# Scores of the second batch as three single-pass products of split tiles in place of two-pass fp32 products

## The chip, the cores and the metric

The kernel runs on one core of a Trainium2 chip. The metric is the device time of one execution in microseconds, as the median of three runs.

## The reference

Channel attention over two batches of 6016 tokens and 256 channels is followed by two feed-forward layers; only the first lines bear on the change.

```python
qn = q / (np.linalg.norm(q, axis=1, keepdims=True) + 1e-06)
kn = k / (np.linalg.norm(k, axis=1, keepdims=True) + 1e-06)
s = kn.transpose(0, 2, 1) @ qn / tau          # per batch: 256 x 256, summed over 6016 tokens
a = softmax(s)                                # -max, exp, / (sum + 1e-9)
x = v @ a
h = x @ w_in;  x = (h - np.tanh(h)) @ w_out   # 256 -> 2048 -> 256, 12032 tokens
y = (sigmoid(x @ w_gate) * (x @ w_val)) @ w_out2   # 256 -> 1536 -> 256
```

## The kernel before

The second attention product is folded into the first layer's weights, so that TensorE's main work is the two feed-forward layers. They run in 240 steps ("quads") of up to 512 tokens times two, phase A (hidden, tanh) and phase B (gated) for each batch; a quad of phase A has seven wide products and four down products with two halves each, and each of these 15 is made of three fp32r matmuls (high times high, low times high, high times low part). ScalarE copies the high parts (rounded to fp32r), VectorE subtracts them for the low parts and does the sums between products.

The raw scores of the second batch (k transposed times q, over all tokens, not yet normed) are slipped into phase A of the first batch: 24 groups of two token tiles (the last has one), one behind each of 24 quads, into a PSUM bank of their own. Group g is loaded by DMA, squared by ScalarE (the sums of squares go to GpSimd) at the end of its quad, and multiplied by TensorE at the end of the quad behind it, after `m5(after)` and before `m6` of the next quad. Four fp32 matmuls of 128x128 by 128x256 make a group; each shows as two records in the trace.

Of the kernel before, what the change touches and what calls it, by code (L numbers as in the profile page):

```python
# [17 lines left out]
def attention_moe_kernel(nc, q, k, v_t, tau, w_in, w_out, w_gate, w_val, w2_out, out_t):  # L18
    F32 = mybir.dt.float32
# [6 lines left out]
    P = 128  # L26
# [54 lines left out]
    with ctx:  # L81
        def sem(name):
            return ctx.enter_context(nc.semaphore(name))

        def at(name, shape, dt, offset):
            return nc.alloc_sbuf_tensor_at(name, shape, dt, offset=offset)
# [44 lines left out]

        ATT = W7 + 8 * UNIT7
        qk1_raw = at("qk1_raw", [P, 2, 2, G1, C], F32, ATT)
        qk1_sq = at("qk1_sq", [P, 2, 2, G1, C], F32, ATT + 8192)
        a_t0 = at("a_t0", [P, CK, C], F32, ATT + 16384)
        sq_acc0 = at("sq_acc0", [P, 2, G, C], F32, ATT + 18432)
        sq_acc1 = at("sq_acc1", [P, 2, G1, C], F32, ATT + 24576)
# [47 lines left out]
        wo_hi_done = sem("wo_hi_done")  # L185
        wo_lo_done = sem("wo_lo_done")
        qk1_sq_done = sem("qk1_sq_done")
        qk1_acc_done = sem("qk1_acc_done")
        s1_done = sem("s1_done")
        sums_made = sem("sums_made")  # L190
# [127 lines left out]
        def group_count(g):  # L318
            return 1 if g == GROUPS1 - 1 else G1
# [35 lines left out]
        def _(sp):  # L355
# [53 lines left out]
            def load_qk1(g):  # L409
                if g >= 2:  # L410
                    sp.wait_ge(qk1_sq_done, g - 1)
                    sp.wait_ge(s1_done, g - 1)
                for x in range(2):
                    sp.dma_start(qk1_raw[:, g % 2, x, 0:group_count(g), :],
                                 qk_v[1][x][:, G1 * g:G1 * g + group_count(g), :]).then_inc(qk1_loaded[g % 2], 16)
# [44 lines left out]
        @block.gpsimd  # L460
        def _(pool):
            pool.memset(one[:, :], 1.0).then_inc(one_set, 1)
            pool.memset(ones[0][:, :], 1.0).then_inc(consts_set, 1)
            pool.memset(ident[0][:, :], 0.0).then_inc(consts_set, 1)
            pool.memset(sq_acc0[:, :, :, :], 0.0).then_inc(acc_cleared, 1)
            pool.wait_ge(consts_set, 2)
            pool.affine_select(out=ident[0][:, :], in_=ident[0][:, :], compare_op=ALU.not_equal, fill=1.0, base=0,
                               pattern=[[-1, P]], channel_multiplier=1).then_inc(consts_set, 1)
            pool.memset(sq_acc1[:, :, :, :], 0.0).then_inc(qk1_acc_done, 4)

            def second_consts():

                pool.wait_ge(hi21_done, hidden_before(at_quad[0, "B", 0, 0].s))
                pool.wait_ge(lo21_done, hidden_before(at_quad[0, "B", 0, 0].s))
                pool.memset(ones[1][:, :], 1.0).then_inc(consts_set, 1)
                pool.memset(ident[1][:, :], 0.0).then_inc(consts_set, 1)
                pool.wait_ge(consts_set, 5)
                pool.affine_select(out=ident[1][:, :], in_=ident[1][:, :], compare_op=ALU.not_equal, fill=1.0, base=0,
                                   pattern=[[-1, P]], channel_multiplier=1).then_inc(consts_set, 1)

            def combine7(b, ph, n):

                u = unit(b, ph, n)
                r = w7_raw[:, u % 2]
                if ph == "A":
                    pool.wait_ge(piece_evac, evacs7(u))
                else:
                    pool.wait_ge(w7_loaded[u % 2], loads7(u))
                pool.tensor_tensor(r[:, 4, :], r[:, 0, :], r[:, 1, :], ALU.subtract).then_inc(t_made, 1)  # L489
                pool.tensor_tensor(r[:, 5, :], r[:, 2, :], r[:, 0, :], ALU.subtract).then_inc(t_made, 1)  # L490
                pool.wait_ge(t_made, 4 * u - 2)
                pool.tensor_tensor(r[:, 6, :], r[:, 5, :], r[:, 1, :], ALU.add).then_inc(t_made, 1)
                pool.wait_ge(t_made, 4 * u - 1)
                pool.tensor_tensor(r[:, 7, :], r[:, 3, :], r[:, 6, :], ALU.subtract).then_inc(t_made, 1)

            def lo7(b, ph, n):
                u = unit(b, ph, n)
                pool.wait_ge(w7_hi_done, u + 2)
                w = w7[:, place7(ph, n)]
                for a, z in ((0, 2), (2, 4), (4, 6), (6, 7)):  # L500
                    pool.tensor_tensor(w[:, LO, a:z, :], w7_raw[:, u % 2, 1 + a:1 + z, :],  # L501
                                       w[:, HI, a:z, :].bitcast(F32), ALU.subtract).then_inc(w7_lo_done, 1)

            def wo_lo(b, ph, j):
                u = WO_FIRST[b, ph] + j
                pool.wait_ge(wo_hi_done, u + 1)
                for f in range(2):
                    w = wo[:, place_wo(2 * j + f)]
                    pool.tensor_tensor(w[:, LO, :], wo_raw[:, u % 2, f, :], w[:, HI, :].bitcast(F32), ALU.subtract)\  # L509
                        .then_inc(wo_lo_done, 1)  # L510

            def group_acc(g):
                pool.wait_ge(qk1_sq_done, g + 1)
                pool.wait_ge(qk1_acc_done, 4 * g + 4)
                for x in range(2):
                    for t in range(group_count(g)):
                        tot = sq_acc1[:, x, t, :]
                        pool.tensor_tensor(tot, tot, qk1_sq[:, g % 2, x, t, :], ALU.add)\  # L518
                            .then_inc(qk1_acc_done, 2 // group_count(g))

            wo_lo(0, "A", 0)
            combine7(0, "A", 1)
            wo_lo(0, "A", 1)
            lo7(0, "A", 1)

            for Q in quads:
                for n in units_at(Q):
                    combine7(*n)
                    lo7(*n)
                for n in wo_units_at(Q):  # L530
                    wo_lo(*n)
                g = group_at(quads[Q.s - 1]) if Q.s > 0 else None
                if g is not None:
                    group_acc(g)
                if Q.s == CHAIN[0]:
                    second_consts()
# [3 lines left out]
        def _(pe):  # L540
            def scores(raw, t, m, out, first, last):

                return nc.tensor.matmul(out, raw[:, 1, t, m * P:(m + 1) * P], raw[:, 0, t, :], start=first, stop=last,  # L543
                                        skip_group_check=True)
# [68 lines left out]
                ins.then_inc(piece_done, 1)  # L613

            def group1(g):
                pe.wait_ge(qk1_loaded[g % 2], 32 * (g // 2 + 1))
                if g == 0:
                    pe.wait_ge(piece_evac, 16)
                count = group_count(g)
                for m in range(CK):  # L620
                    for t in range(count):
                        ins = scores(qk1_raw[:, g % 2], t, m, ring[:, 3, m * C:(m + 1) * C], g == m == t == 0,
                                     g == GROUPS1 - 1 and t == count - 1)
                ins.then_inc(s1_done, 1)

            def wide(Q, part, c, out, first):
# [152 lines left out]
        def _(act):  # L779
# [63 lines left out]
            def group_sq(g):  # L843
                count = group_count(g)
                act.wait_ge(qk1_loaded[g % 2], 32 * (g // 2 + 1))
                if g >= 2:
                    act.wait_ge(qk1_acc_done, 4 * g)
                A.activation(qk1_sq[:, g % 2, :, 0:count, :], qk1_raw[:, g % 2, :, 0:count, :], ACT.Square)\  # L848
                 .then_inc(qk1_sq_done, 1)

            def first_hi(part):
# [239 lines left out]
        def _(dve):  # L1091
# [52 lines left out]
            def inverse_sums(b):  # L1144
                dve.wait_ge(exp_done, CK * (b + 1))
                link(V.tensor_scalar(stat[:, 2, :], stat[:, 1, :], 1e-9, None, ALU.add))
                V.reciprocal(stat[:, 2, :], stat[:, 2, :]).then_inc(inv_sum_done, 1)

            def copy_scores():
                dve.wait_ge(s1_done, GROUPS1)  # L1150
                V.tensor_copy(s_sb[:, :, :], ring[:, 3].rearrange("p (m c) -> p m c", m=CK)).then_inc(s_copied, 1)
# [116 lines left out]
            def hidden_quad(Q):  # L1268
                u4(Q)
                tile11(Q)  # L1270
                if Q.q == 0 and Q.g > 0:
                    x_lo(Q.g, 6)
                c22(Q)
                lo11(Q)
                tile12(Q)
                tile22(Q)
                lo12(Q, 1)
                tile21(Q)
                lo22(Q, 2)
                lo21(Q)  # L1280
                n = Q.g + 1
                if Q.q == 1:
                    sum1(n)
                    sum2(n)
                if 2 <= Q.q <= 5:
                    x_lo(n, Q.q - 2)
                if Q.q == 6:
                    sum4(n)
                    sum3(n)
                if Q.q == Q.nq - 1:  # L1290
                    x_lo(n, 4)
                    x_lo(n, 5)
                if Q.s == S_COPY:
                    copy_scores()
# [90 lines left out]
```

## Time and profile before

| | before |
|---|---|
| time, median of 3 runs | 2168.93 us (2168.27 to 2173.4) |
| the profiled execution's own time | 2168.94 us |
| its span in the trace | 2166.8 us |
| TensorE matmul (PE) busy | 2150.8 us, 99% |
| TensorE weight load (PEld) busy | 1808.9 us, 83%, mean of one 188 ns |
| VectorE (DVE) busy | 1412.8 us, 65% |
| ScalarE (ACT) busy | 1300.8 us, 60% |
| chain of work that ended last | PE 98%, DMA 1% |
| matmuls of L543 into `ring` (scores of the second batch) | 188 records, 44.4 us busy |

Records of matmuls overlap, and their ends are modelled, so the pace of TensorE is best read from the distance between starts. The granted clock was 0.998 of full speed.

### The profile page before, as it was taken

What the parts mean: (1) busy time and instruction counts of PE and PEld (TensorE: products, weight loads), DVE (VectorE), ACT (ScalarE), POOL (GpSimd) and SP (SyncE); (2) the same over time, 40 slices, a digit from 0 to 9 for tenths busy, and PEclk for the clock granted to TensorE, in tenths of its full rate; (3) what the DMA queues carried; (4) which work ended last, traced back from release to release, by engine and by line L of the source; (5) the groups of instructions that cost most, each with busy time, mean ns of one, the idle gap of its engine ahead of it and who ended that gap; (6) DMA issues with size and microseconds to landing.
All of it is one profiled execution on the core that took longest, in us unless ns stands there. A gap on an engine that the chain in (4) does not pass through costs nothing.

```text
span 2166.8 us, 27828 instructions
## 1 busy us (share of the span) xinstructions
PE 2150.8 (99%) x9653; PEld 1808.9 (83%) x9653; DVE 1412.8 (65%) x2143; ACT 1300.8 (60%) x2202; POOL 319.5 (15%) x475
## 2 busy tenths in 40 slices
PE   9999999999999999999999999999999999999999
PEld 7788888888988888888898888888898888888888
DVE  5676666666766666666556777777786665566654
ACT  5676666666665565555557666666676555455554
POOL 0432121211670000000044000000067000000000
PEclk9999999999999999999999999999999999999999
DMA  9102212112120010100111101101112001010000
GB/s 312 43 11 68 69 40 69 39 66 71 42 66 15 26 39 0 40 17 21 64 40 52 39 1 39 39 1 37 43 56 66 20 20 39 1 40 27 11 20 18
DMA packets 57821, 93.55 MB, mean 43 GB/s; under 512 B 4433, under 2 KB 32337, under 8 KB 57681
## 3 DMA queue, kind: packets, MB, share of 16 engines
q1 hardware_dynamic: 57680, 91.77, 12.6%
q8 instruction: 77, 1.26, 0.2%
q14 instruction: 64, 0.52, 0.1%
HBM read 67.11 MB, written 24.64 MB: 42 GB/s over the span
## 4 chain that ended last, share of the span: by engine, by line
PE 98%; DMA 1%; DVE 0%; ACT 0%; issue 0%; SPq 0%; DVEq 0%
PE ring L347 51%; PE acc L347 41%; PE acc L543 2%; PE ring L543 2%; PE ring L610 1%; DMA qk_raw<-k 0%; PE acc L610 0%; DMA raw<-x_kept 0%; PE acc L567 0%; DVE work L1214 0%; ACT out_sb L984 0%; PE ring L576 0%; SPq L358 0%; ACT work L922 0%; ACT s_sb L798 0%
## 5 line engine op out<-in xcount | busy, mean ns | idle before, releaser
L347 PE MATMUL ring<-xp,w 128*128 128x512 f32 (+1 forms) x5040 | 1271.3, 387 | 2.3 <-DVE work L1214 2.2
L347 PEld LDWEIGHTS ring<-xp,w 128*128 128x128 f32 x5040 | 945.5, 188 | 182.2 <-DVE work L1214 4.5
L347 PE MATMUL acc<-gp,wo 128*128 128x512 f32 (+1 forms) x4032 | 1032.6, 386 | 1.2 <-DVE gp L1260 0.5
L347 PEld LDWEIGHTS acc<-gp,wo 128*128 128x128 f32 x4032 | 755.9, 188 | 146.2 <-DVE gp L1260 2.8
L1214 DVE TENSOR_TENSOR work<-ring,work 128x512 f32<-128x512 f32 (+1 forms) x240 | 163.3, 680 | 250.7 <-PE ring L347 249.0
L962 ACT ACTIVATE gp<-work 128x512 fp32r<-128x512 f32 (+1 forms) x144 | 89.7, 623 | 321.2 <-DVE work L1240 321.2
L1206 DVE TENSOR_TENSOR ring<-ring,work 128x512 f32<-128x512 f32 (+1 forms) x240 | 165.1, 688 | 163.0 <-PE ring L347 162.3
L1260 DVE TENSOR_TENSOR gp<-work,gp 128x512 fp32r<-128x512 f32 (+1 forms) x240 | 168.4, 702 | 101.2 <-ACT gp L962 91.9
L1265 DVE TENSOR_TENSOR gp<-work,gp 128x512 fp32r<-128x512 f32 (+1 forms) x240 | 164.9, 687 | 102.7 <-ACT gp L970 102.7
L893 ACT ACTIVATE work<-ring 128x512 f32<-128x512 f32 (+1 forms) x240 | 141.1, 588 | 106.8 <-PE ring L347 106.7
L887 ACT ACTIVATE ring<-ring 128x512 f32<-128x512 f32 (+1 forms) x240 | 137.5, 573 | 17.4 <-PE ring L347 1.1
L922 ACT ACTIVATE work<-ring 128x512 f32<-128x512 f32 (+1 forms) x144 | 84.9, 589 | 93.2 <-PE ring L347 92.6
L509 POOL TENSOR_TENSOR wo<-wo_raw,wo 128x256 fp32r<-128x256 f32 x56 | 48.5, 886 | 508.4 <-ACT wo L841 508.4
L501 POOL TENSOR_TENSOR w<-w_raw,w 128x256 fp32r<-128x256 f32 (+1 forms) x156 | 105.0, 705 | 123.3 <-ACT w L828 123.3
L518 POOL TENSOR_TENSOR sq_acc<-sq_acc,qk_sq 128x256 f32<-128x256 f32 x94 | 66.5, 738 | 305.1 <-ACT qk_sq L848 305.1
L1219 DVE TENSOR_TENSOR work<-ring,work 128x512 f32<-128x512 f32 (+1 forms) x96 | 65.3, 681 | 62.6 <-ACT work L899 62.6
L970 ACT ACTIVATE gp<-work 128x512 fp32r<-128x512 f32 (+1 forms) x144 | 89.6, 622 | 25.0 <-DVE work L1246 23.2
L1240 DVE TENSOR_TENSOR work<-ring,work 128x512 f32<-128x512 f32 (+1 forms) x144 | 97.9, 680 | 8.9 <-ACT work L922 1.2
L899 ACT ACTIVATE work<-ring 128x512 f32<-128x512 f32 (+1 forms) x96 | 56.4, 588 | 77.6 <-PE ring L347 77.6
L936 ACT ACTIVATE gp<-work 128x512 fp32r<-128x512 f32 (+1 forms) x96 | 59.9, 624 | 71.7 <-DVE work L1219 71.7
L1246 DVE TENSOR_TENSOR work<-work 128x512 f32<-128x512 f32 (+1 forms) x144 | 99.7, 692 | 0.3
L489 POOL TENSOR_TENSOR w_raw<-w_raw 128x128 f32<-128x128 f32 x39 | 25.1, 643 | 417.2 <-DMA w_raw<-w_val 408.0
(104 smaller groups left out, 1591.1 us busy)
## 6 DMA issues: line engine op xcount, KB each, us to landing
raw<-v_t SPq DMA_DIRECT2D x20, 512.0 KB, 5.1
x_kept<-out_sb SPq DMA_DIRECT2D x20, 512.0 KB, 3.0
raw<-x_kept SPq DMA_DIRECT2D x20, 512.0 KB, 4.9
out_t<-out_sb SPq DMA_DIRECT2D x20, 512.0 KB, 3.0
wo_raw<-w_out SPq DMA_DIRECT2D x28, 256.0 KB, 3.0
qk_raw<-q SPq DMA_DIRECT2D x24, 256.0 KB, 2.7
qk_raw<-k SPq DMA_DIRECT2D x24, 256.0 KB, 3.0
qk_raw<-q SPq DMA_DIRECT2D x15, 384.0 KB, 3.5
```

The lines of the kernel that those rows point to most:

```text
L347: ins = nc.tensor.matmul(out, w[c][a], x[c][d], start=first and n == 0, stop=last and n == len(terms) - 1, skip_group_check=True)
L501: pool.tensor_tensor(w[:, LO, a:z, :], w7_raw[:, u % 2, 1 + a:1 + z, :], w[:, HI, a:z, :].bitcast(F32), ALU.subtract).then_inc(w7_lo_done, 1)
L887: A.activation(y, x, ACT.Copy).then_inc(seeded, 1)
L893: A.activation(work[:, W5, 0:Q.w], banks(Q.s)[1], ACT.Copy).then_inc(m5_kept, 1)
L962: A.activation(gp[:, 1 - Q.q % 2, HI, 0:Q.w], work[:, W12, 0:Q.w], ACT.Copy).then_inc(hi12_done, 1)
L970: A.activation(gp[:, 2 + Q.q % 2, HI, 0:Q.w], work[:, W22, 0:Q.w], ACT.Copy).then_inc(hi22_done, 1)
L1206: V.tensor_tensor(m5_bank, x, work[:, W5, 0:Q.w], ALU.add).then_inc(u4_made, 1)
L1214: V.tensor_tensor(work[:, WH, 0:Q.w], banks(Q.s)[0], work[:, W5, 0:Q.w], ALU.add).then_inc(c22_made, 1)
L1240: V.tensor_tensor(w, banks(Q.s)[1], w, ALU.mult).then_inc(tile12_made, 1)
L1246: V.tensor_tensor(w, work[:, WH, 0:Q.w], w, ALU.mult).then_inc(tile22_made, 1)
L1260: V.tensor_tensor(gp[:, g, LO, 0:Q.w], work[:, W12, 0:Q.w], gp[:, g, HI, 0:Q.w].bitcast(F32), ALU.subtract)\
L1265: V.tensor_tensor(gp[:, g, LO, 0:Q.w], work[:, W22, 0:Q.w], gp[:, g, HI, 0:Q.w].bitcast(F32), ALU.subtract)\
```

## The change

The loaded tiles of q and k are split as the other operands are: ScalarE copies them to `qk1_hi` (fp32r), before it squares them; VectorE subtracts in `group_lo`, which stands in the next quad between `lo12` and `tile21`, and gives `qk1_lo`. TensorE then does each score product as three fp32r matmuls through `products`, twelve matmuls in a group in place of four fp32 ones with two records each. `qk1_sq` and `qk1_lo` have one buffer, `qk1_hi` two.

```diff
-        qk1_sq = at("qk1_sq", [P, 2, 2, G1, C], F32, ATT + 8192)
+        qk1_sq = at("qk1_sq", [P, 2, G1, C], F32, ATT + 8192)
+        qk1_lo = at("qk1_lo", [P, 2, G1, C], F32R, ATT + 12288)
+        qk1_hi = at("qk1_hi", [P, 2, 2, G1, C], F32R, ATT + 16384)
...
             def load_qk1(g):
                 if g >= 2:
                     sp.wait_ge(qk1_sq_done, g - 1)
-                    sp.wait_ge(s1_done, g - 1)
+                    sp.wait_ge(qk1_lo_done, g - 1)
...
             def group1(g):
-                pe.wait_ge(qk1_loaded[g % 2], 32 * (g // 2 + 1))
+                pe.wait_ge(qk1_lo_done, g + 1)
                 if g == 0:
                     pe.wait_ge(piece_evac, 16)
                 count = group_count(g)
+                hi, lo = qk1_hi[:, g % 2], qk1_lo
                 for m in range(CK):
                     for t in range(count):
-                        ins = scores(qk1_raw[:, g % 2], t, m, ring[:, 3, m * C:(m + 1) * C], g == m == t == 0,
-                                     g == GROUPS1 - 1 and t == count - 1)
+                        kw, x = slice(m * P, (m + 1) * P), ring[:, 3, m * C:(m + 1) * C]
+                        ins = products(x, [(hi[:, 1, t, kw], lo[:, 1, t, kw])], [(hi[:, 0, t, :], lo[:, 0, t, :])],
+                                       g == m == t == 0, g == GROUPS1 - 1 and t == count - 1)
                 ins.then_inc(s1_done, 1)
...
                 act.wait_ge(qk1_loaded[g % 2], 32 * (g // 2 + 1))
                 if g >= 2:
-                    act.wait_ge(qk1_acc_done, 4 * g)
-                A.activation(qk1_sq[:, g % 2, :, 0:count, :], qk1_raw[:, g % 2, :, 0:count, :], ACT.Square)\
+                    act.wait_ge(s1_done, g - 1)
+                A.activation(qk1_hi[:, g % 2, :, 0:count, :], qk1_raw[:, g % 2, :, 0:count, :], ACT.Copy)\
+                 .then_inc(qk1_hi_done, 1)
+                if g >= 1:
+                    act.wait_ge(qk1_acc_done, 4 * g + 4)
+                A.activation(qk1_sq[:, :, 0:count, :], qk1_raw[:, g % 2, :, 0:count, :], ACT.Square)\
                  .then_inc(qk1_sq_done, 1)
...
+            def group_lo(g):
+
+                count = group_count(g)
+                dve.wait_ge(qk1_hi_done, g + 1)
+                if g >= 1:
+                    dve.wait_ge(s1_done, g)
+                V.tensor_tensor(qk1_lo[:, :, 0:count, :], qk1_raw[:, g % 2, :, 0:count, :],
+                                qk1_hi[:, g % 2, :, 0:count, :].bitcast(F32), ALU.subtract).then_inc(qk1_lo_done, 1)
...
                 lo12(Q, 1)
+                g = group_at(quads[Q.s - 1]) if Q.s > 0 else None
+                if g is not None:
+                    group_lo(g)
                 tile21(Q)
```

## Rows read from the trace of the kernel before

**Rows 1.** Timeline, weight loads of a score group (start us, us, engine, line, instructions).

```profile
223.28 1.71 PEld L543 LDWEIGHTS ring<-qk_raw 128*128 128x128 f32 x8
225.02 1.33 PEld L347 LDWEIGHTS ring<-xp,w 128*128 128x128 f32 x6
```

**Rows 2.** Timeline, weight loads around the one-column products of L576.

```profile
542.31 0.60 PEld L347 LDWEIGHTS ring<-xp,w 128*128 128x128 f32 x3
542.93 1.96 PEld L576 LDWEIGHTS ring<-one,sq_acc 128*128 128x128 f32 x16
...
544.80 1.12 PEld L347 LDWEIGHTS ring<-xp,w 128*128 128x128 f32 x6
```

**Rows 3.** Timeline, ScalarE and VectorE about the end of a quad with a group.

```profile
224.20 1.05 ACT L848 ACTIVATE qk_sq<-qk_raw 128x1024 f32<-128x1024 f32 x1
...
226.12 0.70 DVE L1206 TENSOR_TENSOR ring<-ring,work 128x512 f32<-128x512 f32 x1 [3.19 <-PE ring L347]
...
226.80 0.60 ACT L899 ACTIVATE work<-ring 128x512 f32<-128x512 f32 x1 [1.56 <-PE ring L347]
```

More of the change, by code:

```diff
@@ L187, in attention_moe_kernel @@
         qk1_sq_done = sem("qk1_sq_done")
+        qk1_hi_done = sem("qk1_hi_done")
+        qk1_lo_done = sem("qk1_lo_done")
         qk1_acc_done = sem("qk1_acc_done")
@@ L517, in group_acc @@
                         tot = sq_acc1[:, x, t, :]
-                        pool.tensor_tensor(tot, tot, qk1_sq[:, g % 2, x, t, :], ALU.add)\
+                        pool.tensor_tensor(tot, tot, qk1_sq[:, x, t, :], ALU.add)\
                             .then_inc(qk1_acc_done, 2 // group_count(g))
```

## The prediction

> TensorE bounds the kernel where the change acts: it is busy without gaps, and every score group stands in its stream. So the sum is TensorE's, unless the new work on ScalarE and VectorE makes it wait.
>
> Removed: eight fp32 passes of 256 columns in a full group. They hold TensorE from 223.28 to 225.02 us, 1.74 us or 0.2175 each [rows 1]; all 188 passes cost about 40.9 us. Added: 282 single-pass matmuls of 256 columns. Their pace stands in no row. The single-pass ones of 512 columns follow each other every 0.228 us [rows 1], those of 448 every 0.207 us, and products of one column with a weight load each every 0.117 us [rows 2]. That last pace is a floor from the weight load. From 448 columns down by 0.417 ns a column (full speed) gives 0.127 us; the slope between the two measured widths gives 0.144 us. I take 0.132 us: 282 times that is 37.2 us, so TensorE gains about 3.7 us, with 0.3 us lost at the upper estimate and 7.9 us gained at the floor.
>
> The split should be hidden. ScalarE gets a copy as large as the square of 1.05 us, and idles 1.56 us before its next tanh; VectorE gets about 1.4 us (twice a 0.70 us operation), and idles 3.19 us at the quad's end [rows 3]. The low part is made some 2 us before TensorE wants it. The delayed VectorE tile holds up the seed of the next quad, by about the same 1.4 us, but that ends still before TensorE comes to it. Of the whole 2169 us all this is small.
>
> The strongest way to the other side: the delayed tile and seed, or the low part, make TensorE wait some 0.3 us in each of 24 groups beyond what it gains, and the kernel takes about 2174 us.
>
> I predict 2165.3 us, with a range of 2161 to 2170.5 us. The chances are 0.2 for faster by over 0.3%, 0.74 for within 0.3%, and 0.06 for slower by over 0.3%.

## The result and the profile after

| | before | after |
|---|---|---|
| time, median of 6 runs | 2169.89 us (2168.27 to 2173.4) | 2163.17 us (2160.39 to 2165.45) |
| ratio | | 0.9966, 95% interval 0.9953 to 0.9979 |
| the profiled execution's own time, span | 2168.94, 2166.8 us | 2162.32, 2160.5 us |
| PE / PEld busy | 2150.8 / 1808.9 us | 2146.6 / 1809.3 us |
| DVE / ACT busy | 1412.8 / 1300.8 us | 1439.0 / 1319.7 us |

The kernel is faster by 6.7 us, 0.34%, with an interval of 0.21% to 0.47%. VectorE and ScalarE have more work, 26 and 19 us, and TensorE has less. From 80 to 2160 us the granted clock is 1.00 in both traces.

The timeline of the kernel after, weight loads around one score group (start us, us, engine, line, instructions; the twelve loads of the group stand singly because their operands alternate):

```profile
223.35 0.64 PEld L351 LDWEIGHTS ring<-xp,w 128*128 128x128 f32 x3
224.03 0.19 PEld L351 LDWEIGHTS ring<-qk_hi 128*128 128x128 f32 x1
224.26 0.19 PEld L351 LDWEIGHTS ring<-qk_hi,qk_lo 128*128 128x128 f32 x1
...
225.33 0.19 PEld L351 LDWEIGHTS ring<-qk_hi,qk_lo 128*128 128x128 f32 x1
225.45 0.19 PEld L351 LDWEIGHTS ring<-qk_lo,qk_hi 128*128 128x128 f32 x1
225.57 1.24 PEld L351 LDWEIGHTS ring<-xp,w 128*128 128x128 f32 x6
226.85 1.32 PEld L351 LDWEIGHTS acc<-gp,wo 128*128 128x128 f32 x6
```

A matmul of the group follows the one before after 0.120 us (225.33 to 225.45 to 225.57). The first load of a group stands 0.23 us ahead of the second, because it is made under the last 512-column matmul of `m5`. From the first load of `m5` to the first load two products behind the group it is 223.35 to 226.85, 3.50 us. Before, the same stretch was

```profile
222.60 0.64 PEld L347 LDWEIGHTS ring<-xp,w 128*128 128x128 f32 x3
...
226.38 1.32 PEld L347 LDWEIGHTS acc<-gp,wo 128*128 128x128 f32 x6
```

3.78 us, with the group between them [rows 1]. That is 0.28 us less in a full group. All 23 full groups of the two traces have these 3.78 and 3.50 us, and the half group behind them has 2.73 and 2.57 us; together 6.6 us. Between the groups nothing changed: from the first load of `m5` ahead of the first group to the first load two products behind the last one it is 338.5 us before and 331.9 us after, 6.6 us less, which is the measured gain. The two ends of that stretch, before:

```profile
186.78 0.64 PEld L347 LDWEIGHTS ring<-xp,w 128*128 128x128 f32 x3
...
525.29 1.32 PEld L347 LDWEIGHTS acc<-gp,wo 128*128 128x128 f32 x6
```

and after:

```profile
188.37 0.64 PEld L351 LDWEIGHTS ring<-xp,w 128*128 128x128 f32 x3
...
520.27 1.32 PEld L351 LDWEIGHTS acc<-gp,wo 128*128 128x128 f32 x6
```

Called "the stretch of the groups" below, it is the sharpest measure of a variant here, since single executions differ ahead of it: in the traces it begins at any time between 186.8 and 192.2 us.

The new work, and what it left of idle time, in the timeline of the kernel after:

```profile
220.97 1.22 DVE L1165 TENSOR_TENSOR qk_lo<-qk_raw,qk_hi 128x1024 fp32r<-128x1024 f32 x1
...
223.36 0.58 ACT L897 ACTIVATE ring<-ring 128x512 f32<-128x512 f32 x1
...
224.95 1.05 ACT L854 ACTIVATE qk_hi<-qk_raw 128x1024 fp32r<-128x1024 f32 x1
...
225.90 1.05 ACT L858 ACTIVATE qk_sq<-qk_raw 128x1024 f32<-128x1024 f32 x1
226.58 0.70 DVE L1225 TENSOR_TENSOR ring<-ring,work 128x512 f32<-128x512 f32 x1 [1.80 <-PE ring L351]
...
227.28 0.60 ACT L909 ACTIVATE work<-ring 128x512 f32<-128x512 f32 x1 [0.33 <-PE ring L351]
```

The low part is done at 222.19 us, 1.8 us before the group's first weight load. The seed of the next quad (L897) ends at 223.94 us, 1.6 us before the loads of `m6` that wait for it. ScalarE's idle time ahead of its tanh went from 1.56 to 0.33 us: 0.95 us went to the second operation (224.95 to 225.90 us), and 0.28 us because TensorE comes earlier. VectorE's idle time ahead of its sum went from 3.19 to 1.80 us [rows 3]. The releaser of both is still TensorE, so neither engine came late.

The waits of TensorE (waited for: us in total, times, longest), before:

```profile
PE acc L543 <- DMA qk_raw<-k: 5.4, 2, 4.2
PE acc L593 <- ACT s_sb L798: 2.9, 1, 2.9
PE ring L347 <- DVE work L1214: 2.2, 4, 1.0
```

and after:

```profile
PE acc L547 <- DMA qk_raw<-k: 4.1, 1, 4.1
PE acc L597 <- ACT s_sb L804: 2.8, 1, 2.8
PE ring L351 <- DVE work L1233: 1.6, 4, 0.6
```

No new wait has come. The first line, at the start of the kernel where the change has no part, differs by 1.3 us in these two executions.

### The profile page after: what moved, and what is told of

Read it like the earlier page. It is cut to its first block, busy times and chain, and to the rows that moved or that the text cites. A ratio compares the mean times of both kernels' runs of the same rounds, so it can differ in the third digit from the quotient of the medians.

```text
span 2160.5 us, 28087 instructions
## 1 busy us (share of the span) xinstructions
PE 2146.6 (99%) x9747; PEld 1809.3 (84%) x9747; DVE 1439.0 (67%) x2167; ACT 1319.7 (61%) x2226; POOL 321.8 (15%) x475
## 4 chain that ended last, share of the span: by engine, by line
PE 99%; DVE 0%; ACT 0%; issue 0%; DMA 0%; SPq 0%; DVEq 0%
PE ring L351 53%; PE acc L351 41%; PE acc L547 2%; PE ring L614 1%; PE acc L614 0%; PE acc L571 0%; DMA qk_raw<-k 0%; DVE work L1233 0%; ACT out_sb L994 0%; PE ring L580 0%; PE acc L597 0%; ACT s_sb L804 0%; DVE s_sb L1141 0%; ACT w_raw L820 0%; DVE s_sb L1148 0%
## 5 line engine op out<-in xcount | busy, mean ns | idle before, releaser
L972 ACT ACTIVATE gp<-work 128x512 fp32r<-128x512 f32 (+1 forms) x144 | 89.7, 623 | 320.7 <-DVE work L1259 320.7
L897 ACT ACTIVATE ring<-ring 128x512 f32<-128x512 f32 (+1 forms) x240 | 137.4, 573 | 16.1 <-PE ring L351 0.7
L980 ACT ACTIVATE gp<-work 128x512 fp32r<-128x512 f32 (+1 forms) x144 | 89.7, 623 | 25.2 <-DVE work L1265 24.2
L946 ACT ACTIVATE gp<-work 128x512 fp32r<-128x512 f32 (+1 forms) x96 | 59.9, 624 | 71.7 <-DVE work L1238 71.7
L967 ACT ACTIVATE gp<-work 128x512 fp32r<-128x512 f32 (+1 forms) x96 | 59.9, 624 | 56.4 <-DVE work L1253 56.4
```

Source lines behind the costliest of these rows:

```text
L897: A.activation(y, x, ACT.Copy).then_inc(seeded, 1)
L972: A.activation(gp[:, 1 - Q.q % 2, HI, 0:Q.w], work[:, W12, 0:Q.w], ACT.Copy).then_inc(hi12_done, 1)
L980: A.activation(gp[:, 2 + Q.q % 2, HI, 0:Q.w], work[:, W22, 0:Q.w], ACT.Copy).then_inc(hi22_done, 1)
```

## The experiments

Each ratio is against runs of the kernel before on the same chip: 2170.52 us for the first four experiments, 2169.99 us for the next four, 2170.35 us for the last two. The changed kernel's 2164.08 us belongs to the first four; from the fifth on, a distance from it crosses chips and is unsure by 1 us or so, so the stretch of the groups in the traces stands beside it.

### The changed kernel again

> The changed kernel unaltered, to have it beside the others on this chip. Theory (the gain is TensorE's: twelve matmuls at about 0.122 us in place of eight at 0.2175 us, 0.28 us less in each full group): 6 to 7 us less than the kernel before, a ratio of 0.997. Rival (part of the 6.7 us is the luck of the runs): under 4 us less.

Measured: 2164.08 us, ratio 0.9970 (0.9958 to 0.9981), 6.4 us less. The stretch of the groups takes 331.9 us again. The gain is no luck of the runs; this is the mark for the others, called "the changed kernel" below.

### The split alone

```diff
-                        ins = products(x, [(hi[:, 1, t, kw], lo[:, 1, t, kw])], [(hi[:, 0, t, :], lo[:, 0, t, :])],
-                                       g == m == t == 0, g == GROUPS1 - 1 and t == count - 1)
+                        ins = scores(qk1_raw[:, g % 2], t, m, x, g == m == t == 0,
+                                     g == GROUPS1 - 1 and t == count - 1)
...
                     sp.wait_ge(qk1_lo_done, g - 1)
+                    sp.wait_ge(s1_done, g - 1)
```

> The high and low tiles are made as in the changed kernel, and TensorE waits for them, but multiplies the loaded tiles with the fp32 products of before; the next load of a tile waits for both. Theory (the split is wholly hidden): the time of the kernel before within 1 us. Rival (the split costs waits that ate a part of TensorE's gain): 2 us or more over the kernel before. Rival (the rearranged loads and buffers bring the gain): 3 us or more under it.

Measured: 2169.95 us, ratio 0.9999 (0.9990 to 1.0008). The stretch of the groups takes 338.5 us, as before. The copy, the subtraction, the single buffers and the moved load cost nothing and bring nothing. Its timeline shows the fp32 group behind the subtraction at its old pace, 226.40 to 228.13 us for eight passes:

```profile
223.33 1.22 DVE L1166 TENSOR_TENSOR qk_lo<-qk_raw,qk_hi 128x1024 fp32r<-128x1024 f32 x1
...
226.40 1.71 PEld L548 LDWEIGHTS ring<-qk_raw 128*128 128x128 f32 x8
...
228.13 1.33 PEld L351 LDWEIGHTS ring<-xp,w 128*128 128x128 f32 x6
```

### The three products without the low part

```diff
-                pe.wait_ge(qk1_lo_done, g + 1)
+                pe.wait_ge(qk1_hi_done, g + 1)
...
-                hi, lo = qk1_hi[:, g % 2], qk1_lo
+                hi = lo = qk1_hi[:, g % 2]
...
-                g = group_at(quads[Q.s - 1]) if Q.s > 0 else None
-                if g is not None:
-                    group_lo(g)
```

> VectorE's low part is left out; TensorE makes the same three products from the high part alone (so the scores take the high part three times). Theory: the time of the changed kernel within 1 us, since TensorE has the same matmuls and never waited for the low part. Rival (the subtraction between lo12 and tile21 delays the seed of the next quad): 2 us or more under the changed kernel.

Measured: 2162.85 us, ratio 0.9966 (0.9952 to 0.9979), 1.2 us under the changed kernel's 2164.08 and 0.3 us under its first 2163.17, with overlapping intervals. This is a little more than the 1 us of the theory against one of the two medians, and not the 2 us of the rival. The traces settle it: the stretch of the groups takes 331.9 us with and without the subtraction, so it is hidden, and the 1.2 us lie elsewhere in the executions.

### Products of half the width

```diff
-                        ins = products(x, [(hi[:, 1, t, kw], lo[:, 1, t, kw])], [(hi[:, 0, t, :], lo[:, 0, t, :])],
-                                       g == m == t == 0, g == GROUPS1 - 1 and t == count - 1)
+                        for n in range(2):
+                            qw = slice(n * P, (n + 1) * P)
+                            ins = products(x[:, qw], [(hi[:, 1, t, kw], lo[:, 1, t, kw])],
+                                           [(hi[:, 0, t, qw], lo[:, 0, t, qw])],
+                                           g == m == t == n == 0, g == GROUPS1 - 1 and t == count - 1)
```

> Each product of 128x256 is made as two of 128x128 beside each other: 564 matmuls of 128 columns in place of 282 of 256. If the pace of 0.122 us is a floor from the weight load (0.117 us for products of one column), each keeps 0.117 to 0.122 us and the kernel takes 564 x 0.12 - 282 x 0.122 = 33 us more than the changed one, 2196 us. If the columns set the pace (256 columns at full clock 0.107 us, plus 0.015), 128 columns take 0.068 us, and the kernel takes only about 4 us more, 2167 us.

Measured: 2192.87 us, ratio 1.0101 (1.0088 to 1.0115), 28.8 us over the changed kernel, which is 564 x 0.111 less 282 x 0.120. The loads of its timeline come 0.111 us apart:

```profile
229.90 0.19 PEld L351 LDWEIGHTS ring<-qk_hi 128*128 128x128 f32 x1
230.01 0.19 PEld L351 LDWEIGHTS ring<-qk_hi,qk_lo 128*128 128x128 f32 x1
230.12 0.19 PEld L351 LDWEIGHTS ring<-qk_lo,qk_hi 128*128 128x128 f32 x1
```

Half the columns save 0.009 us of 0.120 only: a matmul that brings its own 128 columns of weights did not go below about 0.111 us, and the products of 256 columns lie just above that floor. (The Trainium skill, "TensorE: Matmul & The Clock Gate", section "LDWEIGHTS (loading the stationary operand)", gives a weight load P / 1.2 ns; by that formula 128 columns take an estimated 107 ns. The pace of 0.111 us is 4 ns over that; the duration of 188 ns that the profile gives one load does not.)

### One product in place of three

```diff
-                hi, lo = qk1_hi[:, g % 2], qk1_lo
+                hi = qk1_hi[:, g % 2]
...
-                        ins = products(x, [(hi[:, 1, t, kw], lo[:, 1, t, kw])], [(hi[:, 0, t, :], lo[:, 0, t, :])],
-                                       g == m == t == 0, g == GROUPS1 - 1 and t == count - 1)
+                        ins = nc.tensor.matmul(x, hi[:, 1, t, kw], hi[:, 0, t, :], start=g == m == t == 0,
+                                               stop=g == GROUPS1 - 1 and t == count - 1, skip_group_check=True)
...
-                g = group_at(quads[Q.s - 1]) if Q.s > 0 else None
-                if g is not None:
-                    group_lo(g)
```

> One product in place of three: the high parts alone, no low part made, so the scores have the precision of the rounded operands. Theory (TensorE's stream is the time): 188 matmuls less at 0.122 us, 22.9 us less than the changed kernel, about 2140 us. Rival (with so short a group, the seed or the first tanh of the next quad, behind ScalarE's copy and square, hold TensorE up): 2145 us or more.

Measured: 2140.86 us (2140.30 to 2141.45), ratio 0.9866 (0.9852 to 0.9879), 29.1 us under the kernel before on its chip and 23.2 us under the changed kernel on the other. The stretch of the groups takes 309.3 us, 22.6 us less than in the changed kernel: 0.120 us for each of the 188 matmuls. The group of its timeline holds four loads, and the next product comes 0.58 us behind its start:

```profile
220.66 0.64 PEld L351 LDWEIGHTS ring<-xp,w 128*128 128x128 f32 x3
221.34 0.65 PEld L627 LDWEIGHTS ring<-qk_hi 128*128 128x128 f32 x4
...
221.92 1.24 PEld L351 LDWEIGHTS ring<-xp,w 128*128 128x128 f32 x6
...
224.16 0.59 ACT L908 ACTIVATE work<-ring 128x512 f32<-128x512 f32 x1
```

The stretch that took 3.50 us takes 2.54. The tanh (L908) now has no idle time ahead: ScalarE is the late one, but TensorE does not yet wait for it: between the groups its stream takes the same time as before.

### The high copy three times

```diff
                A.activation(qk1_hi[:, g % 2, :, 0:count, :], qk1_raw[:, g % 2, :, 0:count, :], ACT.Copy)\
                  .then_inc(qk1_hi_done, 1)
+                act.wait_ge(qk1_hi_done, 3 * g + 1)
+                A.activation(qk1_hi[:, g % 2, :, 0:count, :], qk1_raw[:, g % 2, :, 0:count, :], ACT.Copy)\
+                 .then_inc(qk1_hi_done, 1)
+                act.wait_ge(qk1_hi_done, 3 * g + 2)
+                A.activation(qk1_hi[:, g % 2, :, 0:count, :], qk1_raw[:, g % 2, :, 0:count, :], ACT.Copy)\
+                 .then_inc(qk1_hi_done, 1)
...
-                dve.wait_ge(qk1_hi_done, g + 1)
+                dve.wait_ge(qk1_hi_done, 3 * g + 3)
```

> ScalarE makes the high copy three times in each group, 2.1 us more of work before the next quad's first tanh, which had 0.33 us of idle time left ahead of it. Theory (that tanh is some 1 us off TensorE's path, counted from the low part of the first tile, done 1.0 us before TensorE loads its weights for it): TensorE waits about 2.1 - 0.3 - 1.0 = 0.8 us a group, in all about 19 us over the changed kernel. Rival (no slack behind the idle time): 1.8 us a group, 42 us. Rival (ScalarE's work is free at this size): within 1 us of the changed kernel.

Measured: 2183.72 us, ratio 1.0064 (1.0051 to 1.0078), 19.6 us over the changed kernel, 0.8 us a group. The stretch of the groups is 19.5 us longer than in the changed kernel, 351.4 us. Its timeline shows the chain: tanh late, tile late, high and low copies late, and the loads of TensorE idle before them (in brackets: us, releaser).

```profile
222.21 0.58 ACT L915 ACTIVATE work<-ring 128x512 f32<-128x512 f32 x1
...
222.82 0.69 DVE L1244 TENSOR_TENSOR work<-ring,work 128x512 f32<-128x512 f32 x1 [2.74 <-ACT work L915]
223.43 0.68 DVE L1239 TENSOR_TENSOR work<-ring,work 128x512 f32<-128x512 f32 x1
...
224.16 0.53 PEld L351 LDWEIGHTS ring<-xp,w 128*128 128x128 f32 x3 [0.47 <-DVE work L1239]
...
225.11 1.24 PEld L351 LDWEIGHTS acc<-gp,wo 128*128 128x128 f32 x6 [0.42 <-DVE gp L1275]
```

Not only the low part of the first tile, as the theory counted, but also VectorE's sum behind the late tile (L1239) releases TensorE; the size was met nonetheless.

### The low part twice

```diff
-                pe.wait_ge(qk1_lo_done, g + 1)
+                pe.wait_ge(qk1_lo_done, 2 * g + 2)
...
                 V.tensor_tensor(qk1_lo[:, :, 0:count, :], qk1_raw[:, g % 2, :, 0:count, :],
                                 qk1_hi[:, g % 2, :, 0:count, :].bitcast(F32), ALU.subtract).then_inc(qk1_lo_done, 1)
+                dve.wait_ge(qk1_lo_done, 2 * g + 1)
+                V.tensor_tensor(qk1_lo[:, :, 0:count, :], qk1_raw[:, g % 2, :, 0:count, :],
+                                qk1_hi[:, g % 2, :, 0:count, :].bitcast(F32), ALU.subtract).then_inc(qk1_lo_done, 1)
```

> VectorE makes the low part twice, 1.22 us more between lo12 and tile21. In the changed kernel it ended its quad's work 1.80 us before TensorE released its next operation, but the seed of the next quad, behind tile21 and a ScalarE copy, ended at 223.94 us, and the weights of m6 were loaded from 225.57 us. Theory: hidden still, within 1 us of the changed kernel. Rival (the seed comes late): 5 us or more over it.

Measured: 2164.38 us, ratio 0.9973 (0.9963 to 0.9983), 0.3 us over the changed kernel, which ran on the other chip; against the kernel before on its own chip 5.6 us less, where the changed kernel had 6.4 and 6.7. It is not wholly hidden: the stretch of the groups takes 333.9 us, 2.0 us more than in the changed kernel. Most of the 23 full groups have the same 3.50 us with their neighbours, but eight have 3.59 to 3.86 us. Among the waits of the weight loads in its trace are the seed of the next quad (L897), as the rival said, with 1.2 us where the changed kernel has 0.2 us, and the low part, which has no such line in the changed kernel:

```profile
PEld ring L351 <- ACT ring L897: 1.2, 5, 0.3
...
PEld ring L351 <- DVE qk_lo L1168: 0.6, 3, 0.2
```

So VectorE's room ahead of the last tiles is a little less than two subtractions.

### The low part at the end of VectorE's quad

```diff
                 lo12(Q, 1)
-                g = group_at(quads[Q.s - 1]) if Q.s > 0 else None
-                if g is not None:
-                    group_lo(g)
                 tile21(Q)
                 lo22(Q, 2)
                 lo21(Q)
+                g = group_at(quads[Q.s - 1]) if Q.s > 0 else None
+                if g is not None:
+                    group_lo(g)
```

> The low part is made behind lo21 in place of before tile21; nothing else is changed. Theory (the place hides it): lo21 ended at 224.2 us less the 1.2 us that it no longer waits, so at 223.0 us, and the subtraction would end at about 224.2 us, when TensorE asks for the group at 224.03 us: 0.2 to 0.5 us of wait in a group, 4 to 12 us over the changed kernel, which spends the gain. Rival (TensorE's queue or other slack absorbs it): within 1 us of the changed kernel.

Measured: 2167.62 us, ratio 0.9987 (0.9979 to 0.9996), 3.5 us over the changed kernel on the other chip, and 2.4 us under the kernel before on its own: over half of the gain is gone. The stretch of the groups takes 337.3 us, 5.4 us more than in the changed kernel, inside the 4 to 12 us of the theory. Its timeline:

```profile
224.57 1.22 DVE L1165 TENSOR_TENSOR qk_lo<-qk_raw,qk_hi 128x1024 fp32r<-128x1024 f32 x1
224.92 0.64 PEld L351 LDWEIGHTS ring<-xp,w 128*128 128x128 f32 x3
...
225.84 0.19 PEld L351 LDWEIGHTS ring<-qk_hi 128*128 128x128 f32 x1 [0.28 <-DVE qk_lo L1165]
...
227.26 1.24 PEld L351 LDWEIGHTS ring<-xp,w 128*128 128x128 f32 x6
```

The load waits 0.24 us longer than in the changed kernel (0.92 us behind the loads of `m5`, not 0.68), but loads run ahead of the stream, and the group ends only 0.12 us later (224.92 to 227.26, 2.34 us, against 2.22 us). So it is in 19 of the 23 full groups, 2.3 us in all. In the other four VectorE comes to the low part some 0.65 us later still, the load waits 0.9 us, and the group ends 0.72 to 0.77 us later, 3.0 us in all. The waits of the weight loads in its trace, and one of the four:

```profile
PEld ring L351 <- DVE qk_lo L1165: 9.1, 23, 0.9
```

```profile
190.50 0.19 PEld L351 LDWEIGHTS ring<-qk_hi 128*128 128x128 f32 x1 [0.93 <-DVE qk_lo L1165]
```

### fp32 products of half the width, in the kernel before

```diff
-                        ins = scores(qk1_raw[:, g % 2], t, m, ring[:, 3, m * C:(m + 1) * C], g == m == t == 0,
-                                     g == GROUPS1 - 1 and t == count - 1)
+                        for n in range(2):
+                            ins = nc.tensor.matmul(ring[:, 3, m * C + n * P:m * C + (n + 1) * P],
+                                                   qk1_raw[:, g % 2, 1, t, m * P:(m + 1) * P],
+                                                   qk1_raw[:, g % 2, 0, t, n * P:(n + 1) * P],
+                                                   start=g == m == t == n == 0,
+                                                   stop=g == GROUPS1 - 1 and t == count - 1, skip_group_check=True)
```

> The kernel before, with each fp32 product of 128x256 made as two of 128x128 beside each other: 376 passes of 128 columns in place of 188 of 256. Theory (a fp32 pass goes at half a column per clock at 2.4 GHz, 128 columns 0.107 us, near the pace of 0.111 us that 128 columns of single-pass products had): 376 x 0.111 = 41.7 us in place of 40.9 us, so within 2 us of the kernel before. Rival (a pass costs its 0.2175 us whatever its width, as a fixed price of fp32): 41 us more, 2211 us. This tells whether the 0.2175 us that the change took away were columns.

Measured: 2171.76 us, ratio 1.0008 (1.0000 to 1.0017), 1.4 us over the kernel before; the stretch of the groups is 1.4 us longer too, 339.9 us. From the group's first load to the next product's it is 1.90 us:

```profile
225.69 1.98 PEld L623 LDWEIGHTS ring<-qk_raw 128*128 128x128 f32 x16
227.59 1.22 PEld L347 LDWEIGHTS ring<-xp,w 128*128 128x128 f32 x6
```

The first load of these sixteen stands 0.227 us ahead of the second, under the 512-column matmul before it, so the pace of the passes is the rest, 1.67 us over 15: 0.112 us. Taken the same way, the eight passes of 256 columns in the kernel before have 0.216 us (1.74 less 0.227, over 7). Half the columns take little over half the time, so the price of a pass is no fixed one. At 0.83 ns a column, two clocks at 2.4 GHz, 256 columns are 0.213 us and 128 are 0.107 us. At 128 columns the pass is at the floor of 0.111 us that the single-pass products had, so what a column costs there can't be told from this run.

### The order of the three products

```diff
-                        ins = products(x, [(hi[:, 1, t, kw], lo[:, 1, t, kw])], [(hi[:, 0, t, :], lo[:, 0, t, :])],
-                                       g == m == t == 0, g == GROUPS1 - 1 and t == count - 1)
+                        kh, kl, qh, ql = hi[:, 1, t, kw], lo[:, 1, t, kw], hi[:, 0, t, :], lo[:, 0, t, :]
+                        for n, (a, d) in enumerate(((kh, qh), (kh, ql), (kl, qh))):
+                            ins = nc.tensor.matmul(x, a, d, start=g == m == t == n == 0,
+                                                   stop=g == GROUPS1 - 1 and t == count - 1 and n == 2,
+                                                   skip_group_check=True)
```

> The changed kernel with the three products of a score in the order high-high, high-low, low-high, so that two neighbours have the same weights. Theory (each matmul loads its own weights under the stream of the one before, and the columns set the pace of 0.120 us): the time of the changed kernel within 1 us, 2164 us. Rival (the pace is the weight load's, and a repeated load is saved or cheaper): 94 loads less, 3 us or more under it.

Measured: 2163.01 us, ratio 0.9965 (0.9951 to 0.9978), 1.1 us under the changed kernel's 2164.08 us and 0.2 us under its first 2163.17 us. The stretch of the groups takes 331.9 us in both orders. The loads are all there, 0.120 us apart. The records name both operands, the streamed one first, so that `qk_lo,qk_hi` and `qk_hi,qk_lo` are the two mixed products, one of which now has the weights of the high-high product before it; both come at the pace of the rest:

```profile
202.56 0.19 PEld L630 LDWEIGHTS ring<-qk_hi,qk_lo 128*128 128x128 f32 x1
202.68 0.19 PEld L630 LDWEIGHTS ring<-qk_hi 128*128 128x128 f32 x1
202.80 0.19 PEld L630 LDWEIGHTS ring<-qk_lo,qk_hi 128*128 128x128 f32 x1
```

The order changes nothing that can be measured.

## Why the prediction was right, and which term was mis-sized

The measured outcome, 6.7 us less (2163.17 against 2169.89 us, ratio 0.9966), is the shortening of TensorE's own stream. Its weight loads, which keep step with its matmuls, show it. With its neighbours (the three matmuls ahead of it and the six behind) a full group of score products took 3.78 us before and takes 3.50 us after, in each of the 23 full groups; with the half group that is 6.6 us, and between the groups the stream takes the same time in both kernels. In such a group eight fp32 passes of 256 columns, 0.216 us apart, became twelve single-pass matmuls 0.120 us apart. With what is lost where the widths change, the group's own share is 1.74 us against 1.46 us, 0.2175 us a pass against 0.122 us a matmul.

- That TensorE bounds the kernel here, and the sum is its stream's: right. With one product in place of three, 188 matmuls less, the kernel took 2140.86 us, and in the traces its groups took 22.6 us less than in the changed kernel, 0.120 us for each matmul left out.
- That the copy on ScalarE and the subtraction on VectorE are hidden: right. With both made but TensorE still multiplying the loaded tiles in fp32, the kernel took 2169.95 us against 2170.52 us, ratio 0.9999 (0.9990 to 1.0008), and its groups took their old time. The subtraction took 1.22 us, where 1.4 us had been reckoned. ScalarE kept 0.33 us of idle time ahead of its next tanh: the copy took 0.95 us of the 1.56 us, and 0.28 us went because TensorE came earlier.
- The strongest way to the other side, waits of 0.3 us a group beyond the gain: did not come. More work than the change's brings it on: with the subtraction made twice TensorE waited 2.0 us in all, with the subtraction at the end of VectorE's quad 5.4 us (2167.62 us), and with 2.1 us more of ScalarE's work in each group 19.5 us (2183.72 us). Its time was also summed wrongly: 24 waits of 0.3 us beyond the gain are 7.2 us, about 2176 us and not 2174 us.
- The pace of a single-pass matmul of 256 columns: the mis-sized term. It was put at 0.132 us, between a slope drawn through the paces at 448 and 512 columns (0.144 us) and a full-speed line down from 448 (0.127 us). It measured 0.120 us, or 0.122 us with the group's edges. Times 282, these 0.010 us are 2.9 us, the gap between the 3.7 us that were forecast and the 6.6 us in the traces. The step that failed is the slope: the pace of 0.207 us at 448 columns came from one stretch of the trace (541 to 609 us), and in many other stretches of the same trace the 448-column matmuls stand 0.203 us apart. From 0.203 us the same slope gives 0.128 us and the same line 0.123 us: drawn over 64 columns and carried on over 192, a slope makes much of a small error. Between 512 and 256 columns the measured slope is (0.227 - 0.120) / 256 us, 0.417 ns a column, which is one clock at 2.4 GHz, and the full-speed line down from 512 alone gives the right pace.
- The upper estimate of 0.144 us a matmul was said to lose 0.3 us. 282 times 0.144 us is 40.6 us, so it still gains 0.3 us; the sign was wrong.
- That the weight load sets a floor of 0.117 us: near. The 0.117 us were read from 16 loads in 1.87 us, of which the first stands under a 448-column matmul; without it the pace is 0.111 us. With single-pass products cut to 128 columns, twice as many, the pace was 0.111 us too, and the kernel took 2192.87 us. The products of 256 columns run 9 ns above that floor, so here the columns set the pace, barely.
- The chances: within 0.3% was held the likeliest, and the median came to 0.34% faster, with an interval (0.21% to 0.47%) that has the bound inside. Which side it is on is not settled by these runs; the changed kernel's second measurement was 0.30%.
- The forecast of 2165.3 us looks closer than its sum was. It was counted from 2168.93 us, the median of three runs; with three more the kernel before stands at 2169.89 us. The gain was 3.0 us short and the starting time 1.0 us low; that these partly cancel, and leave 2.1 us, is luck.

The later pace at 448 columns, from the trace of the kernel before, six loads in 1.22 us:

```profile
1576.43 1.20 PEld L347 LDWEIGHTS ring<-xp,w 128*128 128x128 f32 x6
1577.65 1.20 PEld L347 LDWEIGHTS acc<-gp,wo 128*128 128x128 f32 x6
```

Why 448 columns (0.187 us at 2.4 GHz) cost 16 to 20 ns over their stream, while 256 and 512 columns cost 13 ns, was not tried and stays open.

The column times of both kinds of product fit the Trainium skill: "FP8 and Floating Point Precision", section "TensorE Precision Notes", counts true fp32 as four passes through the array. The trace shows two records 0.216 us apart for 256 columns, 0.432 us in all, which is four times 0.107 us and 5 ns over it. By that the change is three passes for four; the trace agrees for the columns, and the 13 ns over each single-pass matmul take it from 3/4 (0.32 us) to 0.83 (0.36 us).

A version that leaves out the two products with a low part, and so makes the scores from operands rounded to fp32r, took 2140.86 us, ratio 0.9866. It is the fastest here, where that precision of the second batch's scores is enough.

## What to carry to other kernels

An fp32 product here took two passes at half speed, so three full-speed passes save a fourth of the column time at most, and the fixed time of each matmul is taken from that: 0.43 us went to 0.36 us for a product of 256 columns. At 128 columns, by an estimate from two runs, three matmuls at the floor of 0.111 us (0.33 us) would be longer than two fp32 passes of 0.112 us (0.22 us). Take the pace of a new width from several measured widths, from more than one stretch of the trace and from the columns' own time, not from a slope through two neighbours. When a pace is read from weight loads, leave out the first of a run: it stands under the matmul before. Work added to engines that idle is free only where it stands and only up to a size: the same subtraction cost nothing ahead of the last tiles of the quad, 2.0 us when made twice there, and 5.4 us once behind them.

## What the runs showed of the hardware that was not expected

- A matmul that brings 128 columns of weights did not go below 0.111 us, whether single-pass with 128 columns (0.111 us) or an fp32 pass of 1 or 128 columns (0.111 and 0.112 us), though the profile gives each load 188 ns; loads overlap one another and the matmuls.
- Two neighbouring matmuls with the same weights load them twice, at the same pace of 0.120 us.
- A weight load that came 0.24 us late cost the stream 0.12 us, and one that came 0.9 us late cost 0.77 us: 0.12 us are taken up, as the load behind it followed after 0.11 us in place of 0.23 us.
- The pace over the columns' own time at 2.4 GHz is 13 ns at 512 and 256 columns, and 16 to 20 ns at 448, where it differs between stretches of one trace (0.203 and 0.207 us).
